# Two-stage feed-forward behind a channel attention: another drain, and the row's maximum taken in the scaling of the scores

## The chip, the cores and the metric

The kernel runs on 1 core of one Trainium2 chip. The metric is the device time of one execution in microseconds; lower is better. The five engines have queues of their own and meet at semaphores: TensorE (PE; its weight loads are listed as PEld), VectorE (DVE), ScalarE (ACT), GpSimd (POOL) and SyncE (SP), which here issues nearly all DMAs.

## What is computed

The reference, cut to what matters (float32, 6016 tokens of 256 channels):

```python
def attn(q, k, v, tau):                      # q, k, v: (1, 6016, 256)
    qn = q / (norm(q, axis=1, keepdims=True) + 1e-06)
    kn = k / (norm(k, axis=1, keepdims=True) + 1e-06)
    s = kn.transpose(0, 2, 1) @ qn / tau     # 256 x 256, over the channels
    s = s - s.max(-1, keepdims=True)
    a = exp(s)
    a /= a.sum(-1, keepdims=True) + 1e-09
    return v @ a

def moe(x, w_in, w_out, a, b):               # 256 -> 2048 -> 256
    h = x @ w_in
    P = a[0] + a[1] * h + a[2] * h**2 + a[3] * h**3
    Q = 1.0 + abs(b[0]) * abs(h) + abs(b[1]) * h**2
    return P / (Q + 1e-06) @ w_out

def moe2(x, w_gate, w_val, w_out):           # 256 -> 1536 -> 256
    gate = 1.0 / (1.0 + exp(-(x @ w_gate)))
    return gate * (x @ w_val) @ w_out

# result: moe2(moe(attn(q, k, v, tau).reshape(6016, 256), ...), ...)
```

## The kernel before

**Attention.** TensorE multiplies k by q over all 6016 tokens into 256 x 256 scores in PSUM (`ps_kq`, line 958), in two halves `c` of 128 rows; meanwhile ScalarE and VectorE sum the squares for the norms. Half 0 is complete one chunk earlier. For each half VectorE then scales the scores out of PSUM by the reciprocal norms (line 746) and takes the row's minimum (line 748), since `k_inv` has its sign turned: the norm of k was multiplied by `neg_tau`. ScalarE takes the exponential with scale -1 and the minimum as bias (lines 523 and 531), TensorE transposes the half (`turn`, line 964), VectorE copies it to `att_t` (line 750), and TensorE multiplies it with `w_in` in tiles (`m_tile`, line 933), which makes M, the product of attention and `w_in`. M is split into a high and a low part, the high one on ScalarE (line 489), the low one on VectorE (line 700). Between these steps ScalarE rounds pieces of the weights (`weights_hi`, line 469, `weights_hi_half`, line 473). TensorE's order there is written out: `turn(0)` stands before the last score matmul, then come two M tiles, `turn(1)`, another M tile, and the first products of block 0, each between waits for low parts of M.

**Blocks.** The 6016 tokens are cut into 16 blocks of 376 columns. Every product is made of three matmuls, high x high, high x low and low x high (`product3`, lines 919 to 921). Each block has 8 pairs of hidden tiles (`hidden`), whose rational function is worked out on ScalarE and VectorE, and whose results `add_y` (lines 1035 to 1037) multiplies with `w_out1` into `acc_y`. Then `y` is split into `y_hi` (ScalarE, line 559) and `y_lo` (VectorE, line 779), and 12 gated tiles follow: `gate_and_value` makes two products, ScalarE the sigmoid (line 548), VectorE the multiplication by the value (line 762, `gated`), ScalarE the high half `s_hi` (line 553), VectorE the low half `s_lo` (line 784), and `add_o` (lines 1074 to 1076) adds six matmuls into `acc_o`. `s_hi` and `s_lo` have two buffers each, for even and odd tiles; the splits of a tile wait by `o_added` until the tile two before it has been added.

**Order.** `slots` gives each engine the same list of 8 slots for a block; the tables `HEAD` and `TAIL` say which gated tiles stand in which slot. Tiles 0 to 7 of a block are worked on in the next block's slots 3 to 7, tiles 8 to 11 in slots 0 to 2 of the block after that. `add_o` comes two tiles behind (`add_o_behind`). The steps 16 (`BLOCKS`) and 17 (`BLOCKS + 1`), here called the drain, have no hidden tiles of their own. In step 16, slot 2 ends the last `add_y`, and slot 3 begins with the wait for `y_lo`. In step 17, slots 0 to 2 hold tiles 8 and 9, tile 10, tile 11, and at the end the last two `add_o`.

Of the kernel before, what the change touches and what calls it, by code (L numbers as in the profile page):

```python
# [20 lines left out]
def attention_rational_gated_kernel(nc, q, k, v, tau, w_in, w_out1, coef_a, coef_b, w_gate, w_val, w_out2, out):  # L21
# [3 lines left out]
    ALU = mybir.AluOpType  # L25
# [10 lines left out]
    PAIRS = T1 // 2  # L36
# [59 lines left out]
    with ExitStack() as ctx:  # L96
        def sb(name, shape, dt=F32):
            return ctx.enter_context(nc.sbuf_tensor(name, shape, dt))
# [21 lines left out]
        s_hi, s_lo = [ys[:, 4 + n, :] for n in range(2)], [ys[:, 6 + n, :] for n in range(2)]  # L120
        g_parts = sb("g_parts", [P, 8, TB], F32R)
        g_hi, g_lo = ([g_parts[:, at + 2 * n:at + 2 * n + 2, :] for n in range(2)] for at in (0, 4))
        KQ_W = KQ_T * C
# [50 lines left out]
        k_norm, k_inv = small[:, 0:2], small[:, 2:4]  # L174
        neg_tau, neg_tau_guard = small[:, 4:5], small[:, 5:6]
        neg_min, row_sum, row_inv = small[:, 6:8], small[:, 8:10], small[:, 10:12]
        consts = sb("consts", [P, 7])
# [103 lines left out]
        def hidden_of(i, j):  # L281

            if is_block(i, 0):
                return first_h[j]
            return acc_o if is_block(i, 1) and j < 4 and j % 2 == 0 else ps_h

        def splits_v(i, first):
# [176 lines left out]
        def _(act):  # L464
# [43 lines left out]
            for n in range(2):  # L508
# [8 lines left out]
            act.wait_ge(coefs_ready, 1)  # L517
            nc.scalar.activation(k_norm, k_norm, ACT.Identity, scale=neg_tau,
                                 bias=neg_tau_guard).then_inc(norms_rooted, 1)
            nc.scalar.preload_act_table_set("natural_log_exp_and_others")  # L520
            weights_hi(2)
            act.wait_ge(scores_ready, 1)
            nc.scalar.activation(att_e[:, 0, :], att[:, 0, :], ACT.Exp, scale=-1.0, bias=neg_min[:, 0:1],
                                 accum_out=row_sum[:, 0:1]).then_inc(exps_ready, 1)
# [5 lines left out]
            act.wait_ge(scores_ready, 2)  # L530
            nc.scalar.activation(att_e[:, 1, :], att[:, 1, :], ACT.Exp, scale=-1.0,
                                 bias=neg_min[:, 1:2]).then_inc(exps_ready, 1)
            split_m(M_SPLITS[0])
# [15 lines left out]

            def split_gated(m, tile):  # L550
                act.wait_ge(gated, tile + 1)
                wait_count(act, o_added, tile + (-1))
                nc.scalar.activation(s_hi[m % 2], sg[m % 2], ACT.Copy).then_inc(s_hi_ready, 1)  # L553

# [51 lines left out]
            def step(i, first, carry, head, tail):  # L606
                if splits_v(i, first):
                    split_v(i)
                for j, now, late, old, gone, early, second, left in slots(i, first, carry, head, tail):
# [54 lines left out]
                    if early is not None:  # L664
                        split_gated(*early)
                    gate_first = is_block(i, 1) and second is not None
# [24 lines left out]
        def _(dve):  # L691
# [20 lines left out]
            def constants():  # L712
                dve.wait_ge(coef_spread, 1)
                nc.vector.tensor_scalar(neg_a[:], ps_coef[:, 0:4], -1.0, None, ALU.mult)
                link(nc.vector.tensor_scalar(abs_b[:], ps_coef[:, 4:6], -1.0, None, ALU.mult))
                nc.vector.tensor_tensor(abs_b[:], abs_b[:], ps_coef[:, 4:6], ALU.max)
                link(nc.vector.tensor_scalar(neg_tau, ps_coef[:, 6:7], -1.0, None, ALU.mult))
                nc.vector.tensor_scalar(neg_tau_guard, neg_tau, 1e-6, None, ALU.mult).then_inc(coefs_ready, 1)

# [21 lines left out]
            for c in range(CC):  # L741
                if c == 0:
                    dve.wait_ge(first_scores, 1)
                else:
                    dve.wait_ge(kq_multiplied, NT)
                link(nc.vector.scalar_tensor_tensor(out=att[:, c, :], in0=ps_kq[:, c, :], scalar=k_inv[:, c:c + 1],
                                                    in1=q_inv, op0=ALU.mult, op1=ALU.mult))
                nc.vector.tensor_reduce(neg_min[:, c:c + 1], att[:, c, :], AX_X, ALU.min).then_inc(scores_ready, 1)
                dve.wait_ge(att_turned, c + 1)
                nc.vector.tensor_copy(att_t[:, :, c * P:(c + 1) * P], ps_attt[c]).then_inc(att_t_ready, 1)  # L750
                if c == 1:
                    split_m(M_SPLITS[0])
                dve.wait_ge(sums_guarded, c + 1)
                nc.vector.reciprocal(row_inv[:, c:c + 1], row_sum[:, c:c + 1]).then_inc(row_inv_ready, 1)
                dve.wait_ge(row_inv_ready, c + 1)
# [24 lines left out]

            def split_gated(m, tile):
                dve.wait_ge(s_hi_ready, tile + 1)
                wait_count(dve, o_added, tile + (-1))
                nc.vector.tensor_tensor(s_lo[m % 2], sg[m % 2], as_f32(s_hi[m % 2]),  # L784
                                        ALU.subtract).then_inc(s_lo_ready, 1)
# [53 lines left out]
            def step(i, first, carry, head, tail):  # L839
                if splits_v(i, first):  # L840
                    split_v(i)
                for j, now, late, old, gone, early, second, left in slots(i, first, carry, head, tail):
# [59 lines left out]
                    if early is not None:  # L902
                        split_gated(*early)
                    if second is not None and not second_ahead(i, j, second):
# [10 lines left out]
        def _(pe):  # L915
# [147 lines left out]
            def add_o(m, tile, block_count, final=False):  # L1063

                n = m % 2
                pe.wait_ge(s_lo_ready, tile + 1)
                if m == 0 and is_block(block_count, 0):
                    pe.wait_ge(horner2, RING[1] - 1)
                    pe.wait_ge(w_lo_ready, len(chunks) + 1)
                elif m == 0:  # L1070
                    wait_count(pe, o_ready, block_count)
                for c in range(CC):
                    l_hi, l_lo = w2_hi[:, m, c * P:(c + 1) * P], w2_lo[:, m, c * P:(c + 1) * P]
                    nc.tensor.matmul(acc_o[:, c, :], l_hi, s_hi[n], start=(m == 0), stop=False)  # L1074
                    nc.tensor.matmul(acc_o[:, c, :], l_hi, s_lo[n], start=False, stop=False)  # L1075
                    last = nc.tensor.matmul(acc_o[:, c, :], l_lo, s_hi[n], start=False, stop=(m == T2 - 1))  # L1076
                    if final and m == T2 - 1 and c == 0:
                        last.then_inc(o_half, 1)
                last.then_inc(o_added, 1)

            def add_o_behind(i, m, tile, tail):

                if m >= 2 or tail:
                    add_o((m - 2) % T2, tile + (-2), i + (-1))
# [26 lines left out]
            def step(i, first, carry, head, tail):  # L1111
                for j, now, late, old, gone, early, second, left in slots(i, first, carry, head, tail):
# [9 lines left out]
                    if is_block(i, 1) and j == 2:  # L1122
                        pe.wait_ge(w_lo_ready, len(chunks))
                    if j == y_split_at(i) + 1 and head:
                        pe.wait_ge(y_lo_ready, i)
                    if j > 0 and early is not None:
                        gate_and_value(*early)
                    if gone is not None and not unsplit(gone):
                        add_y((j - 3) % PAIRS, gone, i)
                    if j > 0 and early is not None:  # L1130
                        add_o_behind(i, *early, tail)
# [37 lines left out]
```

## Time and profile before

| | us |
|---|---|
| median of 3 runs | 1203.7 (1203.58 to 1203.78) |
| the profiled execution | 1203.6 |
| its span | 1201.8 |
| PE busy in the span | 1191.7 (99%) |
| DVE busy | 1063.5 (88%) |
| ACT busy | 882.1 (73%) |
| POOL busy | 254.1 (21%) |

The span is the profiled execution from its first to its last recorded instruction; 1.8 us of the device time lie around it. Matmuls are pipelined: a record of 0.33 us is a matmul's whole way, while the next one starts 0.17 us after it. The granted TensorE clock is full throughout. Times in the timeline are from the start of the span.

### The profile page before, as it was taken

How to read it: one execution, taken by the hardware profiler on the slowest of the kernel's cores; microseconds unless marked ns; L12 is line 12 of the kernel's file. 1: busy time of each engine (PE TensorE's matmuls, PEld its weight loads, DVE VectorE, ACT ScalarE, POOL GpSimd, SP SyncE). 2: the span in 40 equal slices, each digit the busy share in tenths (PEclk: the TensorE clock that was granted, in tenths of full speed). 3: DMA queues.
4: the chain of work that ended last, by engine and by line, in shares of the span. 5: the costliest groups of instructions: out<-in, count | busy, mean ns of one | idle time of the engine just before them, and what ended most of it. 6: DMA issues, size and time to landing. Idle time of an engine off the chain costs nothing.

```text
span 1201.8 us, 19545 instructions
## 1 busy us (share of the span) xinstructions
PE 1191.7 (99%) x6774; PEld 1165.7 (97%) x6774; DVE 1063.5 (88%) x1371; ACT 882.1 (73%) x1269; POOL 254.1 (21%) x152
## 2 busy tenths in 40 slices
PE   9998999999999999999999999999999999999998
PEld 8876999999999999999999999999999999999998
DVE  7799999899989989998998989899898989989843
ACT  6898778687777868777786877778687777768632
POOL 0433212121221212122121212212121211212110
PEclk9999999999999999999999999999999999999999
DMA  9820000000000000000000000000000000000000
GB/s 362 307 66 14 1 14 14 13 13 0 13 13 13 13 13 13 0 13 13 13 13 13 13 0 13 13 13 13 13 13 0 13 13 13 13 0 13 0 14 14
DMA packets 16154, 33.81 MB, mean 28 GB/s; under 512 B 1414, under 2 KB 6790, under 8 KB 16134
## 3 DMA queue, kind: packets, MB, share of 16 engines
q1 hardware_dynamic: 15270, 32.77, 7.6%
q10 hardware_dynamic: 864, 0.79, 0.2%
q8 instruction: 11, 0.18, 0.1%
q14 instruction: 9, 0.07, 0.0%
HBM read 27.39 MB, written 6.16 MB: 28 GB/s over the span
## 4 chain that ended last, share of the span: by engine, by line
PE 91%; DVE 6%; issue 1%; DMA 0%; ACT 0%; SPq 0%; DVEq 0%; ACTq 0%
PE ps L921 17%; PE ps L919 17%; PE ps L920 17%; PE ps L1035 7%; PE ps L1036 7%; PE ps L1037 7%; PE ps L1074 5%; PE ps L1076 5%; PE ps L1075 5%; PE ps L958 3%; PE ps L933 1%; DVE work L891 1%; DVE work L870 1%; DVE work L852 1%; DMA kq<-in_q 0%
## 5 line engine op out<-in xcount | busy, mean ns | idle before, releaser
L457 POOL TENSOR_TENSOR g_parts<-work,g_parts 128x752 fp32r<-128x752 f32 x120 | 218.9, 1824 | 812.9 <-ACT g_parts L646 812.9
L636 ACT ACTIVATE work<-ps,neg_a 128x752 f32<-128x752 f32 x114 | 111.9, 981 | 139.3 <-PE ps L921 82.0
L919 PE MATMUL ps<-v_hi,m_hi 128*128 128x376 f32 x512 | 174.1, 340 | 1.0 <-DVE work L876 0.9
L921 PE MATMUL ps<-v_hi,m_lo 128*128 128x376 f32 x512 | 171.5, 335 | 0.0
L920 PE MATMUL ps<-v_lo,m_hi 128*128 128x376 f32 x512 | 170.5, 333 | 0.0
L1035 PE MATMUL ps<-g_parts,w_hi 128*128 128x376 f32 x480 | 160.6, 335 | 0.0
L1036 PE MATMUL ps<-g_parts,w_hi 128*128 128x376 f32 x480 | 160.0, 333 | 0.0
L1037 PE MATMUL ps<-g_parts,w_lo 128*128 128x376 f32 x480 | 159.4, 332 | 0.0
L762 DVE TENSOR_TENSOR work<-work,ps 128x376 f32<-128x376 f32 x192 | 103.9, 541 | 51.9 <-PE ps L921 39.3
L870 DVE TENSOR_TENSOR work<-work,ps 128x752 f32<-128x752 f32 x120 | 112.2, 935 | 37.7 <-ACT work L639 36.0
L674 ACT ACTIVATE work<-work,consts 128x752 f32<-128x752 int32 x118 | 108.4, 919 | 40.3 <-DVE work L891 40.3
L553 ACT ACTIVATE ys<-work 128x376 fp32r<-128x376 f32 x192 | 98.8, 515 | 44.7 <-PE ps L1076 44.6
L1074 PE MATMUL ps<-ys,w_hi 128*128 128x376 f32 x384 | 129.2, 336 | 0.2 <-DVE ys L784 0.2
L919 PE MATMUL ps<-ys,wg_hi 128*128 128x376 f32 x384 | 127.9, 333 | 0.9 <-DVE ys L779 0.8
L921 PE MATMUL ps<-ys,wv_lo 128*128 128x376 f32 x384 | 128.7, 335 | 0.0
L921 PE MATMUL ps<-ys,wg_lo 128*128 128x376 f32 x384 | 128.5, 335 | 0.0
L1076 PE MATMUL ps<-ys,w_lo 128*128 128x376 f32 x384 | 128.5, 335 | 0.0
L919 PE MATMUL ps<-ys,wv_hi 128*128 128x376 f32 x384 | 127.7, 332 | 0.5 <-DVE work L762 0.5
L920 PE MATMUL ps<-ys,wg_hi 128*128 128x376 f32 x384 | 127.9, 333 | 0.0
L1075 PE MATMUL ps<-ys,w_hi 128*128 128x376 f32 x384 | 127.9, 333 | 0.0
L920 PE MATMUL ps<-ys,wv_hi 128*128 128x376 f32 x384 | 127.8, 333 | 0.0
L564 ACT ACTIVATE work<-work,consts 128x752 f32<-128x752 f32 x118 | 108.9, 922 | 25.0 <-DVE work L852 25.0
(135 smaller groups left out, 2869.8 us busy)
## 6 DMA issues: line engine op xcount, KB each, us to landing
work<-in_v SPq DMA_DIRECT2D x16, 376.0 KB, 3.0
out<-work SPq DMA_DIRECT2D x15, 376.0 KB, 2.3
kq<-in_k SPq DMA_DIRECT2D x9, 512.0 KB, 13.0
kq<-in_q SPq DMA_DIRECT2D x9, 512.0 KB, 14.7
before<-in_moe_w_out SPq DMA_DIRECT2D x5, 512.0 KB, 12.7
before<-in_moe_w_in SPq DMA_DIRECT2D x8, 256.0 KB, 7.9
before<-in_moe_w_gate SPq DMA_DIRECT2D x2, 512.0 KB, 9.4
before<-in_moe_w_val SPq DMA_DIRECT2D x2, 512.0 KB, 6.7
```

The source lines that it names most:

```text
L457: nc.gpsimd.tensor_tensor(g_lo[n], g[n], as_f32(g_hi[n]), ALU.subtract).then_inc(g_lo_ready, 1)
L636: nc.scalar.activation(poly[n], h, ACT.Identity, scale=neg_a[:, 3:4], bias=neg_a[:, 2:3])
L870: nc.vector.tensor_tensor(poly[n], poly[n], hidden_of(i, j), ALU.mult).then_inc(horner1, 1)
L919: nc.tensor.matmul(dst, l_hi, r_hi, start=(begins and n == 0), stop=False)
L920: nc.tensor.matmul(dst, l_hi, r_lo, start=False, stop=False)
L921: last = nc.tensor.matmul(dst, l_lo, r_hi, start=False, stop=(ends and n == len(parts) - 1))
L1035: nc.tensor.matmul(acc_y[:, c, :], l_hi, r_hi, start=(j == 0 and x == 0), stop=False)
L1036: nc.tensor.matmul(acc_y[:, c, :], l_hi, r_lo, start=False, stop=False)
L1037: last = nc.tensor.matmul(acc_y[:, c, :], l_lo, r_hi, start=False, stop=(j == PAIRS - 1 and x == 1))
L1074: nc.tensor.matmul(acc_o[:, c, :], l_hi, s_hi[n], start=(m == 0), stop=False)
L1075: nc.tensor.matmul(acc_o[:, c, :], l_hi, s_lo[n], start=False, stop=False)
L1076: last = nc.tensor.matmul(acc_o[:, c, :], l_lo, s_hi[n], start=False, stop=(m == T2 - 1))
```

## The change

There are two parts.

In the drain, `add_o` of tile 10 of block 14, which stood in step 16 between the products of tiles 0 and 1, stands ahead of the wait for `y_lo`. In step 17 `add_o` of tile 8 stands behind the products of tile 11, in front of that of tile 9. Tiles 10 and 11 of the last block get buffers of their own, `last_hi` and `last_lo`, in `g_parts`, which `add_y` reads up to its end; so their splits wait for the last `y_added` instead of `o_added`.

In the attention, one VectorE instruction scales the scores and takes the row's maximum as its accumulator output; a second one on a single column subtracts that from a PSUM column times zero. The sign of tau isn't turned any more, and the exponentials have no scale.

```diff
         g_parts = sb("g_parts", [P, 8, TB], F32R)
+        last_hi, last_lo = ([g_parts[:, at + n, :] for n in range(2)] for at in (0, 4))
...
+        def last_tiles(i, m):
+
+            return is_block(i, BLOCKS + 1) and m >= T2 - 2
...
-            nc.scalar.activation(k_norm, k_norm, ACT.Identity, scale=neg_tau,
-                                 bias=neg_tau_guard).then_inc(norms_rooted, 1)
+            nc.scalar.activation(k_norm, k_norm, ACT.Identity, scale=tau_all,
+                                 bias=tau_guard).then_inc(norms_rooted, 1)
...
-            nc.scalar.activation(att_e[:, 0, :], att[:, 0, :], ACT.Exp, scale=-1.0, bias=neg_min[:, 0:1],
+            nc.scalar.activation(att_e[:, 0, :], att[:, 0, :], ACT.Exp, bias=neg_max[:, 0:1],
                                  accum_out=row_sum[:, 0:1]).then_inc(exps_ready, 1)
...
-            def split_gated(m, tile):
+            def split_gated(m, tile, last=False):
                 act.wait_ge(gated, tile + 1)
-                wait_count(act, o_added, tile + (-1))
-                nc.scalar.activation(s_hi[m % 2], sg[m % 2], ACT.Copy).then_inc(s_hi_ready, 1)
+                if last:
+                    act.wait_ge(y_added, BLOCKS * PAIRS)
+                else:
+                    wait_count(act, o_added, tile + (-1))
+                nc.scalar.activation((last_hi if last else s_hi)[m % 2], sg[m % 2], ACT.Copy).then_inc(s_hi_ready, 1)
...
-                link(nc.vector.scalar_tensor_tensor(out=att[:, c, :], in0=ps_kq[:, c, :], scalar=k_inv[:, c:c + 1],
-                                                    in1=q_inv, op0=ALU.mult, op1=ALU.mult))
-                nc.vector.tensor_reduce(neg_min[:, c:c + 1], att[:, c, :], AX_X, ALU.min).then_inc(scores_ready, 1)
+                link(nc.vector.tensor_tensor_reduce(out=att[:, c, :], in0=ps_kq[:, c, :], in1=q_inv,
+                                                    scale=k_inv[:, c:c + 1], scalar=-3.0e38, op0=ALU.mult,
+                                                    op1=ALU.max, accum_out=row_max[:, c:c + 1]))
+                nc.vector.scalar_tensor_tensor(out=neg_max[:, c:c + 1], in0=ps_spare[:, 0:1], scalar=0.0,
+                                               in1=row_max[:, c:c + 1], op0=ALU.mult,
+                                               op1=ALU.subtract).then_inc(scores_ready, 1)
...
             def add_o_behind(i, m, tile, tail):
 
+                if is_block(i, BLOCKS) and m == 0 or is_block(i, BLOCKS + 1) and m == T2 - 2:
+                    return
...
+                    if is_block(i, BLOCKS) and j == y_split_at(i) + 1:
+                        add_o(T2 - 2, early[1] - 2, i - 1)
                     if j == y_split_at(i) + 1 and head:
                         pe.wait_ge(y_lo_ready, i)
...
+                    if is_block(i, BLOCKS + 1) and j == 2:
+                        add_o(T2 - 4, early[1] - 3, i - 1)
```

VectorE's `split_gated` is changed like ScalarE's, and `add_o` reads `last_hi` and `last_lo` for the last two tiles.

On TensorE, at the start of slot 3 in step 16, the gate product of tile 0 (lines 919 to 921, `wg`) stood right behind `add_o` of tile 9 (lines 1074 to 1076, `w2`). Before:

```order
L1076 MATMUL ps<-ys,w2_lo 128x376
L919 MATMUL ps<-ys,wg_hi 128x376 [waits sig_ready,y_lo_ready]
L920 MATMUL ps<-ys,wg_hi 128x376
L921 MATMUL ps<-ys,wg_lo 128x376
...
L919 MATMUL ps<-ys,wv_hi 128x376 [waits gated]
...
L1074 MATMUL ps<-ys,w2_hi 128x376 [waits s_lo_ready]
```

Now, where lines 1090 to 1092 are `add_o` and 934 to 936 `product3`:

```order
L1092 MATMUL ps<-ys,w2_lo 128x376
L1090 MATMUL ps<-ys,w2_hi 128x376 [waits s_lo_ready]
...
L934 MATMUL ps<-ys,wg_hi 128x376 [waits sig_ready,y_lo_ready]
L935 MATMUL ps<-ys,wg_hi 128x376
...
L934 MATMUL ps<-ys,wv_hi 128x376 [waits gated]
...
L934 MATMUL ps<-ys,wg_hi 128x376 [waits sig_ready]
```

The six matmuls of one `add_o` moved from behind the value product of tile 0 to ahead of the wait for `y_lo`.

On VectorE, at half 0 of the scores, before:

```order
L740 RECIPROCAL small<-small 128x2 [waits norms_rooted,small_step]
L746 SCALAR_TENSOR_TENSOR work<-ps,small,work 128x256 [waits first_scores,small_step]
L748 TENSOR_REDUCE small<-work 128x1 [waits small_step]
L750 COPY before<-ps 128x2x128 [waits att_turned]
L754 RECIPROCAL small<-small 128x1 [waits sums_guarded]
```

And now, where the first ISA row is the new instruction and the second its accumulator read:

```order
L748 RECIPROCAL small<-small 128x2 [waits norms_rooted,small_step]
L754 ISA work,small<-ps,work,small 128x256 [waits first_scores,small_step]
L754 ISA small 128x1
L757 SCALAR_TENSOR_TENSOR small<-ps,small 128x1 [waits small_step]
L761 COPY before<-ps 128x2x128 [waits att_turned]
```

One instruction on 256 columns is gone, and two on one column have come.

## Rows read from the trace of the kernel before

**Rows 1.** The page's head, and its line on TensorE (busy us, share, instructions).

```profile
span 1201.8 us, 19545 instructions
...
PE 1191.7 (99%) x6774; PEld 1165.7 (97%) x6774; DVE 1063.5 (88%) x1371; ACT 882.1 (73%) x1269; POOL 254.1 (21%) x152
```

**Rows 2.** Waits of TensorE: who for whom, us in total, times, longest.

```profile
PE ps L919 <- DVE ys L779: 0.8, 1, 0.8
...
PE ps L1074 <- DVE ys L784: 0.2, 1, 0.2
```

**Rows 3.** Timeline, TensorE, step 16: start, duration, instruction, [idle before, releaser].

```profile
1157.84 0.34 PE L1076 MATMUL ps<-ys,w_lo 128*128 128x376 f32 x1
1159.00 0.44 PE L919 MATMUL ps<-ys,wg_hi 128*128 128x376 f32 x1 [0.83 <-DVE ys L779]
1159.28 0.33 PE L920 MATMUL ps<-ys,wg_hi 128*128 128x376 f32 x1
...
1161.16 0.34 PE L1074 MATMUL ps<-ys,w_hi 128*128 128x376 f32 x1
...
1162.19 0.34 PE L919 MATMUL ps<-ys,wg_hi 128*128 128x376 f32 x1
```

**Rows 4.** Timeline, VectorE and ScalarE, step 16.

```profile
1153.67 0.55 DVE L784 TENSOR_TENSOR ys<-work,ys 128x376 fp32r<-128x376 f32 x1 [2.62 <-ACT ys L553]
...
1157.17 0.80 ACT L559 ACTIVATE ys<-ps 128x752 fp32r<-128x752 f32 x1 [2.59 <-PE ps L1037]
...
1158.01 0.94 DVE L779 TENSOR_TENSOR ys<-ps,ys 128x752 fp32r<-128x752 f32 x1 [2.27 <-ACT ys L559]
...
1161.43 0.55 DVE L762 TENSOR_TENSOR work<-work,ps 128x376 f32<-128x376 f32 x1 [2.03 <-PE ps L921]
```

**Rows 5.** Timeline, TensorE, the last two `add_o`.

```profile
1197.08 0.34 PE L1076 MATMUL ps<-ys,w_lo 128*128 128x376 f32 x1
1197.63 0.44 PE L1074 MATMUL ps<-ys,w_hi 128*128 128x376 f32 x1 [0.22 <-DVE ys L784]
1197.91 0.33 PE L1075 MATMUL ps<-ys,w_hi 128*128 128x376 f32 x1
```

**Rows 6.** Timeline, VectorE and ScalarE, the last gated tile.

```profile
1195.45 0.55 DVE L762 TENSOR_TENSOR work<-work,ps 128x376 f32<-128x376 f32 x1 [0.97 <-PE ps L921]
1196.48 0.52 ACT L553 ACTIVATE ys<-work 128x376 fp32r<-128x376 f32 x1 [1.64 <-PE ps L1076]
1197.03 0.55 DVE L784 TENSOR_TENSOR ys<-work,ys 128x376 fp32r<-128x376 f32 x1 [1.03 <-ACT ys L553]
```

**Rows 7.** Timeline, all engines, half 0 of the scores.

```profile
43.38 1.75 DVE L738 RECIPROCAL work<-work 128x256 f32<-128x256 f32 x1 [1.44 <-ACT work L513]
...
45.14 1.06 ACT L469 ACTIVATE w_hi<-before 128x1024 fp32r<-128x1024 f32 x1
...
45.37 0.48 DVE L746 SCALAR_TENSOR_TENSOR work<-ps,small,work 128x256 f32<-128x256 f32 x1
45.89 0.42 DVE L748 TENSOR_REDUCE small<-work 128x1 f32<-128x256 f32 x1
46.34 0.51 ACT L523 ACTIVATE work<-work,small 128x256 f32<-128x256 f32 x1
46.76 0.19 ACT L523 ACTIVATION_READ_ACCUMULATOR work<-work,small 128x1 f32 x1
...
46.99 0.20 PEld L964 LDWEIGHTS ps<-ident,work 128*128 128x128 f32 x2 [0.25 <-ACT work L523]
```

**Rows 8.** Line 717, one column out of PSUM: duration ns min/median/max.

```profile
L717 DVE TENSOR_SCALAR small<-ps x1: 150/150/150, 23.2 to 23.2; 128x1 f32<-128x1 f32 x1
```

**Rows 9.** Timeline, all engines, behind half 1 of the scores.

```profile
50.86 0.63 ACT L473 ACTIVATE wv_hi<-before 128x512 fp32r<-128x512 f32 x1 [0.21 <-DMA before<-in_moe_w_val]
...
51.90 0.35 DVE L700 SCALAR_TENSOR_TENSOR m_lo<-ps,small,m_hi 128x128 fp32r<-128x128 f32 x1 [0.81 <-ACT m_hi L489]
...
52.31 0.44 PE L919 MATMUL ps<-v_hi,m_hi 128*128 128x376 f32 x1
```

More of the change, by code:

```diff
@@ L174, in attention_rational_gated_kernel @@
         k_norm, k_inv = small[:, 0:2], small[:, 2:4]
-        neg_tau, neg_tau_guard = small[:, 4:5], small[:, 5:6]
-        neg_min, row_sum, row_inv = small[:, 6:8], small[:, 8:10], small[:, 10:12]
+        tau_all, tau_guard = small[:, 4:5], small[:, 5:6]
+        neg_max, row_sum, row_inv, row_max = small[:, 6:8], small[:, 8:10], small[:, 10:12], small[:, 12:14]
         consts = sb("consts", [P, 7])
@@ L530, in _ @@
             act.wait_ge(scores_ready, 2)
-            nc.scalar.activation(att_e[:, 1, :], att[:, 1, :], ACT.Exp, scale=-1.0,
-                                 bias=neg_min[:, 1:2]).then_inc(exps_ready, 1)
+            nc.scalar.activation(att_e[:, 1, :], att[:, 1, :], ACT.Exp,
+                                 bias=neg_max[:, 1:2]).then_inc(exps_ready, 1)
             split_m(M_SPLITS[0])
@@ L664, in step @@
                     if early is not None:
-                        split_gated(*early)
+                        split_gated(*early, last_tiles(i, early[0]))
                     gate_first = is_block(i, 1) and second is not None
@@ L716, in constants @@
                 nc.vector.tensor_tensor(abs_b[:], abs_b[:], ps_coef[:, 4:6], ALU.max)
-                link(nc.vector.tensor_scalar(neg_tau, ps_coef[:, 6:7], -1.0, None, ALU.mult))
-                nc.vector.tensor_scalar(neg_tau_guard, neg_tau, 1e-6, None, ALU.mult).then_inc(coefs_ready, 1)
+                link(nc.vector.tensor_scalar(tau_all, ps_coef[:, 6:7], 1.0, None, ALU.mult))
+                nc.vector.tensor_scalar(tau_guard, tau_all, 1e-6, None, ALU.mult).then_inc(coefs_ready, 1)
             nc.vector.memset(k_acc, 0.0).then_inc(summed, 1)
@@ L779, in split_y, with split_gated @@
                 nc.vector.tensor_tensor(y_lo, acc_y, as_f32(y_hi), ALU.subtract).then_inc(y_lo_ready, 1)
-            def split_gated(m, tile):
+            def split_gated(m, tile, last=False):
+                hi, lo = (last_hi, last_lo) if last else (s_hi, s_lo)
                 dve.wait_ge(s_hi_ready, tile + 1)
-                wait_count(dve, o_added, tile + (-1))
-                nc.vector.tensor_tensor(s_lo[m % 2], sg[m % 2], as_f32(s_hi[m % 2]),
+                if last:
+                    dve.wait_ge(y_added, BLOCKS * PAIRS)
+                else:
+                    wait_count(dve, o_added, tile + (-1))
+                nc.vector.tensor_tensor(lo[m % 2], sg[m % 2], as_f32(hi[m % 2]),
                                         ALU.subtract).then_inc(s_lo_ready, 1)
@@ L902, in step @@
                     if early is not None:
-                        split_gated(*early)
+                        split_gated(*early, last_tiles(i, early[0]))
                     if second is not None and not second_ahead(i, j, second):
@@ L1071, in add_o @@
                     wait_count(pe, o_ready, block_count)
+                r_hi, r_lo = (last_hi[n], last_lo[n]) if final else (s_hi[n], s_lo[n])
                 for c in range(CC):
                     l_hi, l_lo = w2_hi[:, m, c * P:(c + 1) * P], w2_lo[:, m, c * P:(c + 1) * P]
-                    nc.tensor.matmul(acc_o[:, c, :], l_hi, s_hi[n], start=(m == 0), stop=False)
-                    nc.tensor.matmul(acc_o[:, c, :], l_hi, s_lo[n], start=False, stop=False)
-                    last = nc.tensor.matmul(acc_o[:, c, :], l_lo, s_hi[n], start=False, stop=(m == T2 - 1))
+                    nc.tensor.matmul(acc_o[:, c, :], l_hi, r_hi, start=(m == 0), stop=False)
+                    nc.tensor.matmul(acc_o[:, c, :], l_hi, r_lo, start=False, stop=False)
+                    last = nc.tensor.matmul(acc_o[:, c, :], l_lo, r_hi, start=False, stop=(m == T2 - 1))
                     if final and m == T2 - 1 and c == 0:
```

## The prediction

> **What bounds the kernel now.** I read the profile from the whole to the part. The page's head gives 1201.8 us of span, with TensorE busy for 1191.7 of it [rows 1]; the profiled execution itself took 1203.6, so 1.8 us lie outside the span, and the median of the runs is 1203.7. The reader is to see that only about 10 us of TensorE's time are not matmul at all, and that an edit elsewhere pays only where TensorE waits for it. So the second view is the list of TensorE's waits. Two of its entries lie in the drain: one of 0.8 us for `y_lo` at line 779 and one of 0.2 us for the low half of a gated tile at line 784 [rows 2]. The third view, the timeline around these two waits, shows what they really cost, and the same view around the attention's softmax shows which engine holds which there.
>
> **Drain, first place: `y` of block 15 is split.** TensorE starts the last matmul of `add_o` for tile 9 at 1157.84, and the first matmul of the gate of tile 0 at 1159.00, behind `y_lo` [rows 3]. An undisturbed matmul of this form takes the next one's start 0.17 us later: the six of one `add_o` run from 1161.16 to 1162.19, 1.03 us [rows 3]. Without a wait the gate would start at 1158.01. The wait costs 0.99 us, more than the 0.8 that the list gives it, because the list counts from the modelled end of a matmul and not from the next free slot. Besides, the first matmul behind the wait holds the engine for 0.28 us (1159.00 to 1159.28) and not 0.17, as its weights weren't loaded ahead: 0.11 more. Together 1.10 us.
>
> The change puts six matmuls into this hole, `add_o` of tile 10 of the block before. They then run 1158.01 to 1159.04. `y_lo` is written by an instruction that starts at 1158.01 and takes 0.94 us, behind the high half at 1157.17 [rows 4]; both hang on the last `add_y`, which doesn't move, so `y_lo` is there at 1158.95 to 1159.00, as before. The hole is filled to within 0.04 us, and the six matmuls are missing from their old place behind the value product of tile 0. This gives 1.10 us.
>
> What is late next? The old place was a cover: between the value product of tile 0 and the gate product of tile 1 TensorE had 1.03 us of other work. Now the value product of tile 1 needs `gated` of tile 0 with one gate product (1.03 us) between. The last value matmul of tile 0 starts 0.17 before 1161.16, at 1160.99; VectorE's multiplication (line 762) starts at 1161.43, 0.44 us behind it, and takes 0.55 us [rows 3, 4]. `gated` is thus there 0.44 + 0.55 + about 0.04 = 1.03 us after that matmul's start, and wanted 0.17 + 1.03 = 1.20 us after it. There are 0.17 us to spare, if VectorE is free, which it is, since this block has no hidden tiles of its own. The other queues it passes: ScalarE's copy of `acc_o` stays behind tile 11, which stays where it was, relative to TensorE. Nothing is charged here.
>
> **Drain, second place: the last tile.** Before, the gated tiles 10 and 11 use the buffers of 8 and 9, so the high half of tile 11 waits on ScalarE until `add_o` of tile 9 is done. In the trace the product is multiplied at 1195.45, ready at 1196.00, but the high half starts only at 1196.48 and the low half at 1197.03 [rows 6]. TensorE begins the last matmul of tile 10 at 1197.08 and could begin tile 11 at 1197.25; it begins at 1197.63, and again the first matmul holds it 0.28 us (to 1197.91) [rows 5]. That is 0.38 + 0.11 = 0.49 us lost.
>
> The change moves `add_o` of tile 8 behind the gate and value products of tile 11 and gives tiles 10 and 11 buffers of their own in `g_parts`. The products end one `add_o` (1.03 us) earlier: multiplied 1194.42 to 1194.97, high half 1195.01 to 1195.53, low half 1195.57 to 1196.12, by the durations of [rows 6]. TensorE wants tile 11 at 1197.25. The wait is gone with 1.1 us to spare, and it gives the whole 0.49. The new wait, for all of `y_added`, is for something that was over when the split of `y` began at 1157.17 [rows 4] and costs nothing. Between the products of tiles 10 and 11 the cover is gone in the same way as above, with the same 0.17 us to spare. The low half of tile 10 now follows its product at once: the multiplication is two product groups (2.06 us) before 1194.42, at 1192.36, and 0.55 + 0.52 + 0.55 and two links on, at about 1194.06, the low half is done, before VectorE is wanted for tile 11. The copies and stores behind the last matmul stay as they are.
>
> Drain together: 1.10 + 0.49 = 1.59 us. A rule of the Trainium skill speaks on the 0.11 in both terms: "TensorE: Matmul & The Clock Gate", section "Back-to-back issue gap", gives a warm gap of N/2.4 + 2.5 ns, which is an estimate of 159 ns for 376 columns wherever a matmul stands; by it the two holes would give 1.37. The rows show 171 ns in a run and 280 ns behind a wait, so the measurement decides.
>
> **Attention.** Before, each half of the scores takes two VectorE instructions: a scaling out of PSUM, 0.48 us, and the row's minimum, 0.42 us, 45.37 to 46.31 with the links [rows 7]. Now there is one of 256 columns with a read of its accumulator behind it, and one of a single column for the sign. VectorE has no accumulator read in this trace. The nearest row is ScalarE's, 0.19 us, starting 0.42 us behind its instruction; the lower bound for a VectorE one is an instruction on one column, 0.15 us [rows 7, 8]. The sign change reads a PSUM column: 0.15 us [rows 8]. If the 256 columns go at the scaling's pace, the chain is 0.40 + 0.19 + 0.04 + 0.15 = 0.78 instead of 0.94, so 0.16 us shorter. The upper bound of the unknown instruction is the slowest VectorE row of this size, the reciprocal with 1.75 us [rows 7]; I take the scaling's 0.48, as the operands are the same (PSUM, a column, SBUF).
>
> Who waits for this? The first half does lie on TensorE's path: the exponential's sum is read until 46.95, and TensorE loads the weights of the first transposition at 46.99, having idled 0.25 us for it [rows 7]. But ScalarE is busy until 46.20 with weights (45.14 plus 1.06), so the exponential, at 46.34 now, comes at most 0.14 us earlier. The matmul queue then gives back about 0.1, the reload. And this is lost 5 us on: ScalarE waits at 50.86 for the DMA of a piece of `w_val`, behind it follow the high half of an M tile, its low half on VectorE at 51.90 to 52.25, and TensorE's product that waits for it at 52.31 [rows 9]. That DMA doesn't come earlier. I charge the attention with 0, with ends of 0.14 gain and the price of a slow instruction below.
>
> **The sum.** 1203.6 - 1.59 = 1202.0 for the profiled execution, 1202.1 as a median.
>
> **Rivals.**
> *The attention's gain gets through.* If TensorE isn't really held by that DMA's chain at 52.31, or the piece of `w_val` lands a little earlier, 0.14 us go to the end: 1201.9 to 1202.0. For it: TensorE's idle time for the exponential is in the trace. Against it: [rows 9]. It hardly changes the time.
>
> *The waits are worth only what the list says.* If the start behind a wait is no loss but a slot shown late, the drain gives 0.83 + 0.22 = 1.05 us, and the time is 1202.6. Against it: the starts 0.28 and 0.17 apart are plain in [rows 3, 5]. The same price, some 0.5 us, would come from a hand-over between the two neighbouring tiles that takes 0.25 us more than its slack of 0.17 at both places.
>
> *The fused instruction is slow, and the kernel gets slower.* It is a form that this trace doesn't have. Each half would take TensorE with it: the first transposition has no slack but the 0.16 of the shorter chain [rows 7]. At the reciprocal's 1.75 us a half is late by 1.27 - 0.16 = 1.11 us at the first, and about 1.04 at the second, whose exponential has ScalarE in front of it for 0.1 us. So 2.15 us against 1.59: 1204.2, or 1204.3 as a median. It decides from 1.5 us an instruction on, where both halves eat up the drain's gain; for 0.2% slower it would have to take about 2.7 us.
>
> *The moved tile doesn't fill the hole*, since its low half isn't there. Then the first place gives nothing and the time is 1203.2. Against it: that low half is written from 1153.67 on, in 0.55 us [rows 4], and the six matmuls are wanted at 1158.01.
>
> **How the numbers follow.** A measurement of this kernel can tell about 0.2%, 2.4 us, from no change, so 1201.3 to 1206.1 is "the same". Forecast 1202.1: 0.60. Attention's gain gets through: 0.12. Only the list's worth: 0.14. Slow instruction: 0.09, of which 0.02 beyond 1206.1. Hole not filled: 0.03. Something I don't see, to both sides: 0.02. The range 1201.4 to 1203.0 holds the first three and what the medians of two sittings may differ by, and leaves out the slow instruction and the unfilled hole. Faster by over 0.2% would take 2.4 us, 0.8 more than both holes hold: 0.05. Slower by over 0.2%: 0.03. The same: 0.92.
>
> **What would show it.** In the new profile TensorE's wait for line 779's successor is gone or below 0.1 us, with six matmuls of `add_o` before the gate product of tile 0. The last two `add_o` follow each other 0.17 us apart, reading `g_parts`. From the last matmul of `add_y` of block 15 to the end of the span it is 1.6 us shorter. In the attention the fused instruction reads about 0.48 us and its accumulator read below 0.2, and the starts on TensorE from 52.3 us on are as before. I am wrong if a new wait of the value product for `gated` shows at either place, or if the start of the first gate product of block 1 has moved by over 0.3 us.

## The result, and the profile after

| | us |
|---|---|
| before, median of 22 runs | 1203.71 (1203.44 to 1204.51) |
| changed, median of 22 runs | 1202.26 (1201.69 to 1202.98) |
| ratio | 0.9987, 95% interval 0.9981 to 0.9993 |
| the profiled execution | 1203.6 before, 1202.33 changed |
| its span | 1201.8 before, 1200.3 changed |

The kernel became 1.45 us faster. That is clear of the noise and less than 0.2%. The page's head, and its line on TensorE, as in [rows 1]:

```profile
span 1200.3 us, 19547 instructions
...
PE 1190.7 (99%) x6774; PEld 1165.7 (97%) x6774; DVE 1063.1 (89%) x1373; ACT 881.5 (73%) x1269; POOL 253.9 (21%) x152
```

The list of TensorE's waits (who for whom, us in total, times, longest) is whole here. Both entries of [rows 2], for `y_lo` and for the low half of the last tile, are gone, and nothing has come in the drain. The waits that are left lie in the first 160 us; the last of them, 0.2 us for line 773 in block 1, stands in the trace of before as well. That for the DMA of q comes and goes from one run to the next.

```profile
PE ps L1064 <- DVE work L820: 2.8, 4, 1.0
PE ps L964 <- POOL ones L394: 1.0, 1, 1.0
PE ps L934 <- DVE work L891: 0.8, 1, 0.8
PE ps L973 <- DMA kq<-in_q: 0.7, 1, 0.7
PE ps L948 <- DVE before L761: 0.5, 1, 0.5
PE ps L934 <- DVE work L773: 0.5, 2, 0.3
```

The first place in the drain, on TensorE (start, duration, instruction), which answers to [rows 3]. Line 1092 is `add_o`, line 934 the first matmul of a product:

```profile
1157.85 0.33 PE L1092 MATMUL ps<-ys,w_lo 128*128 128x376 f32 x1
1158.03 0.33 PE L1090 MATMUL ps<-ys,w_hi 128*128 128x376 f32 x1
...
1158.88 0.34 PE L1092 MATMUL ps<-ys,w_lo 128*128 128x376 f32 x1
1159.05 0.41 PE L934 MATMUL ps<-ys,wg_hi 128*128 128x376 f32 x1
1159.30 0.34 PE L935 MATMUL ps<-ys,wg_hi 128*128 128x376 f32 x1
...
1161.19 0.33 PE L934 MATMUL ps<-ys,wg_hi 128*128 128x376 f32 x1
```

From the last matmul of tile 9 to the gate product of tile 1 lie the same 18 matmuls as before. It was 4.35 us (1157.84 to 1162.19 in [rows 3]) and is 3.34 (1157.85 to 1161.19): 1.01 us less. One thing is left over. The first gate matmul holds the engine 0.25 us, not 0.17 (a matmul holds the engine from its own start to the start of the next one). The weight loads at the same place show why:

```profile
1158.54 0.19 PEld L1091 LDWEIGHTS ps<-ys,w_hi 128*128 128x128 f32 x1
1158.72 0.19 PEld L1092 LDWEIGHTS ps<-ys,w_lo 128*128 128x128 f32 x1
1159.02 0.19 PEld L934 LDWEIGHTS ps<-ys,wg_hi 128*128 128x128 f32 x1
1159.13 0.19 PEld L935 LDWEIGHTS ps<-ys,wg_hi 128*128 128x128 f32 x1
```

Call the start that a matmul would have in an undisturbed run, 0.17 us behind the one before, its slot (not to be mixed up with the 8 slots of a step). In such a run each load starts 0.17 us behind the load before, one slot ahead of its matmul; this one should have started at 1158.89. The wait for `y_lo` stands ahead of it, and `y_lo` is written until 1158.96 (the instruction starts at 1158.02 and takes 0.94). So the deadline of this wait was the slot of the weight load, and not that of the matmul.

The end, which answers to [rows 5] and [rows 6], first on TensorE, then on ScalarE and VectorE:

```profile
1196.05 0.34 PE L1092 MATMUL ps<-g_parts,w_lo 128*128 128x376 f32 x1
1196.22 0.34 PE L1090 MATMUL ps<-g_parts,w_hi 128*128 128x376 f32 x1
1196.39 0.34 PE L1091 MATMUL ps<-g_parts,w_hi 128*128 128x376 f32 x1
```

```profile
1193.98 0.52 ACT L561 ACTIVATE g_parts<-work 128x376 fp32r<-128x376 f32 x1 [1.04 <-DVE work L773]
```

```profile
1193.40 0.55 DVE L773 TENSOR_TENSOR work<-work,ps 128x376 f32<-128x376 f32 x1 [0.36 <-PE ps L936]
1194.54 0.55 DVE L799 TENSOR_TENSOR g_parts<-work,g_parts 128x376 fp32r<-128x376 f32 x1 [0.59 <-ACT g_parts L561]
```

The last `add_o` follows the one before it 0.17 us on. Its low half is there at 1195.09, over a microsecond ahead of 1196.22.

The attention, which answers to [rows 7]: all engines, half 0 of the scores.

```profile
45.16 1.06 ACT L474 ACTIVATE w_hi<-before 128x1024 fp32r<-128x1024 f32 x1
...
45.39 0.48 DVE L754 CUSTOM_DVE_ANT_0 work<-ps,work,small 128x256 f32<-128x256 f32 x1
45.80 0.08 DVE L754 DVE_READ_ACCUMULATOR2_ANT small<- 128x1 f32 x1
45.92 0.16 DVE L757 SCALAR_TENSOR_TENSOR small<-ps,small 128x1 f32<-128x1 f32 x1
46.13 0.49 ACT L528 ACTIVATE work<-work,small 128x256 f32<-128x256 f32 x1
46.53 0.18 ACT L528 ACTIVATION_READ_ACCUMULATOR work<-work,small 128x1 f32 x1
...
46.80 0.35 PEld L979 LDWEIGHTS ps<-ident,work 128*128 128x128 f32 x2
...
47.01 0.38 PE L979 MATMUL ps<-ident,work 128*128 128x128 f32 x2
```

The fused instruction takes what the scaling took, 0.48 us, and its accumulator read 0.08. The scores are ready 0.69 us after the start (45.39 to 46.08) instead of 0.94, and the exponential starts 0.21 us earlier (46.13 for 46.34). TensorE's transposition starts at 47.01, and at 47.00 before. Its weight load now stands one slot ahead of it (46.80), where before it came together with it (46.99 in [rows 7]).

### The profile page after: what moved, and what is told of

Same layout as the page of the kernel before. It is cut to its first block, busy times and chain, and to the rows that moved or that the text cites. A ratio compares the mean times of both kernels' runs of the same rounds, so it can differ in the third digit from the quotient of the medians.

```text
span 1200.3 us, 19547 instructions
## 1 busy us (share of the span) xinstructions
PE 1190.7 (99%) x6774; PEld 1165.7 (97%) x6774; DVE 1063.1 (89%) x1373; ACT 881.5 (73%) x1269; POOL 253.9 (21%) x152
## 4 chain that ended last, share of the span: by engine, by line
PE 92%; DVE 6%; issue 1%; DMA 0%; ACT 0%; ACTq 0%; DVEq 0%
PE ps L936 17%; PE ps L934 17%; PE ps L935 17%; PE ps L1050 7%; PE ps L1051 7%; PE ps L1052 7%; PE ps L1090 5%; PE ps L1092 5%; PE ps L1091 5%; PE ps L973 3%; PE ps L948 1%; DVE work L906 1%; DVE work L885 1%; DVE work L867 1%; DVE work L820 0%
## 5 line engine op out<-in xcount | busy, mean ns | idle before, releaser
L1090 PE MATMUL ps<-ys,w_hi 128*128 128x376 f32 x380 | 127.7, 336 | 0.0
L1091 PE MATMUL ps<-ys,w_hi 128*128 128x376 f32 x380 | 126.6, 333 | 0.0
```

The lines of the kernel that those rows point to most:

```text
L1090: nc.tensor.matmul(acc_o[:, c, :], l_hi, r_hi, start=(m == 0), stop=False)
L1091: nc.tensor.matmul(acc_o[:, c, :], l_hi, r_lo, start=False, stop=False)
```

## The experiments

The length of the drain is compared by one number of each trace: from the start of VectorE's `y_lo` instruction in step 16 to the start of the last matmul. It is free of what the start of the kernel does from run to run. Before it is 40.59 us (1158.01 to 1198.60), changed 39.07 (1158.02 to 1197.09), 1.52 less. It repeats well: the trace of the attention's part alone, whose drain is the old one, gives 40.60, and the three other traces with the whole new drain (the changed kernel once more and the two lengthened chains below) give 39.06, 39.07 and 39.07.

### The first place alone

```diff
 # kernel before
+                if is_block(i, BLOCKS) and m == 0:
+                    return
                 if m >= 2 or tail:
                     add_o((m - 2) % T2, tile + (-2), i + (-1))
...
+                    if is_block(i, BLOCKS) and j == y_split_at(i) + 1:
+                        add_o(T2 - 2, early[1] - 2, i - 1)
                     if j == y_split_at(i) + 1 and head:
                         pe.wait_ge(y_lo_ready, i)
```

> The kernel before with the step-16 move alone: add_o of tile 10 ahead of the wait for y_lo. Theory (slots, and the weight load behind the wait): from the last add_o matmul of tile 9 to the gate product of tile 1 it is 3.34 us as in the changed kernel, against 4.35 before, so 1.01 us faster, 1202.7. Rival (the wait is worth what the list of waits says): 0.83 us faster, 1202.9, with some other place that gives it back.

Measured: 1202.72 us (11 runs) beside 1203.69 for the kernel before on the same chip (33 runs), 0.97 less. The ratio is 0.9992, interval 0.9983 to 1.0001, so the medians alone don't settle it. The trace does: the drain is 39.56 us long (1157.93 to 1197.49), 1.03 less. The wait in the list had 0.83 us; the slots are what counts.

### The second place alone, and its two halves

```diff
 # e2: own buffers and the move; e4: own buffers alone; e5: the move alone
+        last_hi, last_lo = ([g_parts[:, at + n, :] for n in range(2)] for at in (0, 4))   # e2, e4
...
+                if is_block(i, BLOCKS + 1) and m == T2 - 2:                                 # e2, e5
+                    return
...
+                    if is_block(i, BLOCKS + 1) and j == 2:                                  # e2, e5
+                        add_o(T2 - 4, early[1] - 3, i - 1)
```

> The kernel before with the step-17 part alone: own buffers for tiles 10 and 11, and add_o of tile 8 behind the products of tile 11. Theory (slots): 0.38 of lost slots and 0.11 of a late weight load go, 0.5 us faster, 1203.2. Rival (list of waits): 0.22 us faster, 1203.5.

> The kernel before with own buffers for the last two gated tiles, and no move of add_o. Theory: the split of tile 11 starts when its product is there and ends at 1197.15 us, 0.1 us before TensorE's slot at 1197.25 but after the slot of its weight load at 1197.08; so the 0.38 go and some 0.1 of the late load stays: 0.4 us faster, 1203.3. Rival (the load doesn't matter, only the matmul's slot): the whole 0.5 us, 1203.2, the same as with the move.

> The kernel before with only the move of add_o of tile 8 behind the products of tile 11, and the old buffers. Theory: the splits of tiles 10 and 11 still wait for the adds of 8 and 9, which now come later or at the same time; the low half of 10 comes 0.4 us too late for its add, that of 11 some 0.2 more: 0.6 us slower than before, 1204.3. Rival (the move is what brings the half microsecond): 0.5 us faster.

| | median | before beside it | ratio, interval | drain | against before |
|---|---|---|---|---|---|
| buffers and move | 1203.18 (11 runs) | 1203.69 | 0.9997 (0.9988 to 1.0006) | 1157.98 to 1198.07, 40.09 | -0.50 |
| buffers alone | 1203.31 (11) | 1203.69 | 0.9997 (0.9988 to 1.0006) | 1158.12 to 1198.27, 40.15 | -0.44 |
| move alone | 1204.28 (11) | 1203.81 | 1.0004 (0.9995 to 1.0013) | 1158.27 to 1199.40, 41.13 | +0.54 |

The medians alone, each with an interval that holds 1, would not settle this; the traces do. The buffers bring nearly all. With the buffers alone TensorE's last matmul of tile 10, and the first of tile 11, with its weight load, stand so:

```profile
1197.19 0.34 PE L1089 MATMUL ps<-g_parts,w_lo 128*128 128x376 f32 x1
1197.30 0.19 PEld L1087 LDWEIGHTS ps<-g_parts,w_hi 128*128 128x128 f32 x1
1197.37 0.38 PE L1087 MATMUL ps<-g_parts,w_hi 128*128 128x376 f32 x1
...
1197.58 0.33 PE L1088 MATMUL ps<-g_parts,w_hi 128*128 128x376 f32 x1
```

The low half is written 1196.70 to 1197.25, before the matmul's slot at 1197.37 and after the load's at 1197.20. The matmul starts in time and still holds the engine 0.21 us instead of 0.17. That is a late load without any wait in the list. The move alone does harm: the add of tile 8, for which the split of tile 10 waits, comes behind one more tile's products, and the multiplication and the split of tile 11 queue up behind tile 10's on VectorE and ScalarE. TensorE now waits for both:

```profile
1196.85 0.44 PE L1074 MATMUL ps<-ys,w_hi 128*128 128x376 f32 x1 [0.22 <-DVE ys L784]
...
1198.45 0.44 PE L1074 MATMUL ps<-ys,w_hi 128*128 128x376 f32 x1 [0.30 <-DVE ys L784]
```

### The residue of 0.08 us

```diff
 # changed kernel; in product3, then in step 16, slot 3
                     nc.tensor.matmul(dst, l_hi, r_hi, start=(begins and n == 0), stop=False)
+                    if lo_wait is not None and n == 0:
+                        pe.wait_ge(y_lo_ready, lo_wait)
                     nc.tensor.matmul(dst, l_hi, r_lo, start=False, stop=False)
...
-                    if j == y_split_at(i) + 1 and head:
+                    if is_block(i, BLOCKS) and j == y_split_at(i) + 1:
+                        pe.wait_ge(y_hi_ready, i)
+                        gate_and_value(*early, lo_wait=i)
+                    elif j == y_split_at(i) + 1 and head:
                         pe.wait_ge(y_lo_ready, i)
```

> The changed kernel, where the gate product of tile 0 in step 16 waits for y_hi alone ahead of its first matmul and for y_lo ahead of its second. Theory (what is late is the weight load, one slot ahead of its matmul, held back by the wait for y_lo): the load starts at its slot at 1158.89 and the first two matmuls are 0.17 us apart instead of 0.25; 0.08 us faster than the changed kernel, some 1202.15. Rival (0.25 is the price of a wait as such): no gain, still 0.25 apart.

```profile
1158.97 0.19 PEld L1094 LDWEIGHTS ps<-ys,w_lo 128*128 128x128 f32 x1
1159.13 0.34 PE L1094 MATMUL ps<-ys,w_lo 128*128 128x376 f32 x1
1159.13 0.19 PEld L934 LDWEIGHTS ps<-ys,wg_hi 128*128 128x128 f32 x1
1159.30 0.34 PE L934 MATMUL ps<-ys,wg_hi 128*128 128x376 f32 x1
...
1159.48 0.34 PE L937 MATMUL ps<-ys,wg_hi 128*128 128x376 f32 x1
```

The load is in its slot, the matmuls are 0.18 us apart, although there is still a wait ahead of each of the first two (what they wait for is there). The drain is 39.01 us (1158.27 to 1197.28), 0.06 less than changed. The median is 1202.11 (11 runs, ratio to before 0.9986, interval 0.9977 to 0.9995), which the runs can't tell from the changed kernel's; the gain is seen in the drain of the trace alone.

A second try on the same point put a spare matmul ahead of the wait.

```diff
                         add_o(T2 - 2, early[1] - 2, i - 1)
+                        spare_products(1)
```

> The changed kernel with one spare product (two passes of 128 columns, 0.22 us) ahead of the wait for y_lo, so that y_lo is there before the weight load's slot. Theory (late load): the first gate matmul starts 0.22 us later and the next one 0.17 behind it instead of 0.25, in all 0.14 us slower than the changed kernel, 1202.4. Rival (price of a wait as such): 0.25 apart still, 0.22 us slower.

There is one run of it, 1202.22 us, with a trace, and the gap between the first two gate matmuls looks like the rival's, 0.26 us:

```profile
1159.17 0.19 PEld L934 LDWEIGHTS ps<-ys,wg_hi 128*128 128x128 f32 x1
1159.20 0.42 PE L934 MATMUL ps<-ys,wg_hi 128*128 128x376 f32 x1
...
1159.46 0.33 PE L935 MATMUL ps<-ys,wg_hi 128*128 128x376 f32 x1
```

But the first of them stands at 1159.20, only 0.03 us behind the start of the spare product's second pass. The two passes start at 1159.06 and 1159.17, 0.11 us apart, and the load starts with the second one, in its slot. From the last matmul of `add_o` (1158.89) to the second gate matmul it is 0.57 us, where two steps of 0.17 and two of 0.11 would be 0.56: nearly nothing is lost. The drain is 39.20 us (1158.03 to 1197.23), 0.13 longer than changed. That is the 0.14 of the theory and not the 0.22 of the rival, though from one trace. Here the gap behind the first gate matmul misleads, and the sum over the place does not.

### The attention

```diff
 # e3: kernel before with the changed attention
-                link(nc.vector.scalar_tensor_tensor(out=att[:, c, :], in0=ps_kq[:, c, :], scalar=k_inv[:, c:c + 1],
...
+                link(nc.vector.tensor_tensor_reduce(out=att[:, c, :], in0=ps_kq[:, c, :], in1=q_inv,
...
 # e6 and e9: changed kernel with one or four more reductions a half
+                for _ in range(4):
+                    link(nc.vector.tensor_reduce(small[:, 14 + c:15 + c], att[:, c, :], AX_X, ALU.max))
```

> The kernel before with the attention's part alone. Theory: the scores' chain is 0.23 us shorter (0.69 for 0.92 us), but TensorE comes to the first transposition by its own order at 47.0 us, so it moves by 0.04 us only and the time stays at 1203.7, within 0.1. Rival (the 0.25 us that TensorE's weight load idled before the transposition were on the path): 0.2 us faster, 1203.5.

Measured: 1203.66 us (11 runs) beside 1203.69; ratio 1.0001, interval 0.9992 to 1.001. So there is no gain that a run shows. In the traces there is a small one: from the first transposition to the first `add_raw_y` matmul it is 19.66 us in the kernel before (47.00 to 66.66) and 19.61 in the changed one (47.01 to 66.62), 0.05 less. It repeats: 19.66 to 19.67 in the four traces with the old attention and no late DMA (before, the first place alone, buffers and move, buffers alone), 19.61 to 19.62 in the three with the new one (changed, the wait for `y_hi`, the spare product). Whether it reaches the end can't be told, since the stretch behind it, from there to `y_lo` in step 16, takes 1091.30 to 1091.42 us from trace to trace. The trace of this run showed something else as well: ScalarE waited 1.10 us for the piece of `w_val`, and TensorE 0.61 us for what comes behind it.

```profile
51.73 0.63 ACT L473 ACTIVATE wv_hi<-before 128x512 fp32r<-128x512 f32 x1 [1.10 <-DMA before<-in_moe_w_val]
...
52.27 0.35 ACT L489 ACTIVATE m_hi<-ps,small 128x128 fp32r<-128x128 f32 x1
...
52.73 0.35 DVE L700 SCALAR_TENSOR_TENSOR m_lo<-ps,small,m_hi 128x128 fp32r<-128x128 f32 x1 [1.47 <-ACT m_hi L489]
...
53.14 0.44 PE L922 MATMUL ps<-v_hi,m_hi 128*128 128x376 f32 x1 [0.61 <-DVE m_lo L700]
```

> The changed kernel with one more reduction of 256 columns, linked, in each half of the scores' chain: 0.46 us longer each, 0.23 longer than the kernel before. Theory of the new trace (the first transposition is held by TensorE's own order with about 0.2 us of slack, and behind it a loop over TensorE, ScalarE and VectorE carries every delay on): the product that started at 52.27 us starts at 52.5, and the kernel is some 0.25 us slower than the changed one, 1202.5. The prediction's step (a DMA holds this product, so that 0.15 us are absorbed): it starts at 52.4, 0.1 us slower.

Measured: 1202.45 us (10 runs, ratio to before 0.999, interval 0.998 to 0.9999), 1.18 below the kernel before beside it, where the changed kernel is 1.45 below its own: 0.27 slower than changed. In the trace VectorE began the scores 0.13 us earlier than in the changed kernel's (45.26 for 45.39), so everything is read against that. Now the exponentials hold the transpositions:

```profile
47.09 0.20 PEld L980 LDWEIGHTS ps<-ident,work 128*128 128x128 f32 x2 [0.45 <-ACT work L528]
...
49.85 0.20 PEld L980 LDWEIGHTS ps<-ident,work 128*128 128x128 f32 x2 [0.21 <-ACT work L536]
...
50.79 0.61 ACT L478 ACTIVATE wv_hi<-before 128x512 fp32r<-128x512 f32 x1
...
51.56 0.37 ACT L494 ACTIVATE m_hi<-ps,small 128x128 fp32r<-128x128 f32 x1 [0.15 <-PE ps L949]
...
52.44 0.44 PE L935 MATMUL ps<-v_hi,m_hi 128*128 128x376 f32 x1
```

The product of 52.27 starts at 52.44, with the 0.13 that is 0.30 us later. ScalarE's split at 51.56 was released by TensorE, not by the load of `w_val` ahead of it, so the delay goes round TensorE, ScalarE, VectorE and TensorE again. The prediction's anchor would have given 0.1.

> The changed kernel with four more linked reductions in each half: 1.84 us longer each. This prices the slow fused instruction of the prediction. Theory: 1.6 us at the first transposition and 1.5 at the second, 3.1 us slower than the changed kernel, 1205.4. If the engines behind absorb it, less than 2 us.

Measured: 1206.25 us (10 runs, ratio 1.002, interval 1.001 to 1.0029), 2.62 above the kernel before, so about 4.1 above the changed one. The trace, whose run took 1204.96, shows the mechanism at the expected size: TensorE waits 1.4 and 1.2 us for the two exponentials, and the product of 52.27 starts at 55.20, 2.93 later (3.02 if one counts that VectorE began 0.09 earlier here, at 45.30). The rest goes with the clock: three of the ten runs had a mean granted clock of 1.000 and took 1204.84 to 1205.19, which is the expected 1205.4 within 0.6; the other seven had 0.998 to 0.999 and took 1206.13 to 1206.83. The profiled run was one of the three, so no row shows where the clock was lower, or that the two waits made it so.

### The late piece of `w_val`

The late DMA in the trace of the attention alone suggested that its landing makes the spread of the changed kernel's runs (1201.69 to 1202.98).

```diff
 # e10: as e8, and
+            split_m(M_SPLITS[1])
             weights_hi_half(EARLY - 1, 0)
-            split_m(M_SPLITS[1])
             weights_hi_half(EARLY - 1, 1)
```

> The changed kernel with the wait for y_hi alone, as in e8, and with ScalarE's split of the second M tile ahead of the first half of the piece of w_val, so that a late DMA of that piece can't hold TensorE (it did for 0.6 us in the record of e3, and not in that of the changed kernel). Theory: the median is 0.1 to 0.2 us below that of the changed kernel (0.08 of it by y_hi), some 1202.1, and runs over 1202.5 become rare. Rival (the spread has another cause): only the 0.08, and the spread as before.

> The changed kernel once more, as the reference for the two beside it. 1202.2 to 1202.3, 1.45 us below the kernel before. In the records TensorE loses 0.08 us at the gate product of tile 0 in step 16 and nothing at the last add_o.

The changed kernel again took 1202.19 us (1201.9 to 1202.72, 11 runs; ratio 0.9987, interval 0.9978 to 0.9996), 1.62 below the kernel before beside it; its drain is 39.06 us. The other took 1202.28 (1201.94 to 1202.76, 11 runs; ratio 0.9988, interval 0.9979 to 0.9997): no gain, and the same spread. Its record has ScalarE idle for 0.97 us ahead of the first split; both halves of `w_val` follow, and the next split starts at 52.82 instead of 52.35 in the changed kernel's. What a late DMA can't hold any more, ScalarE's own order now does, with 0.1 to 0.2 us: from the transposition (47.13) to the first `add_raw_y` (66.92) it is 19.79 us and not 19.61, which takes back more than its drain gives (38.99 us). Where the rest of the spread of 1 us comes from stays open. The traces say only where the profiled runs differ: from the first `add_raw_y`, near 67 us, to `y_lo` they agree within 0.12 us, and in the drain within 0.01 where it is the same, while VectorE began the scores at 45.16 to 45.70.

## Why the prediction held, point by point

Forecast were 1202.1 us, 1.6 less than before, in a range of 1201.4 to 1203.0; measured were 1202.26, 1.45 less.

**The drain, first place: right, mis-sized by 0.09.** 1.10 us were forecast and 1.01 came. The step that failed is the last term, 0.11 for a first matmul without its weights: I took it to be gone as soon as `y_lo` came in time for the matmul, "filled to within 0.04 us". It had to come for the weight load one slot earlier and was 0.13 us late for that; 0.08 stayed. The kernel with the wait for `y_hi` ahead of the first matmul shows it by taking that away. The rule in the Trainium skill ("TensorE: Matmul & The Clock Gate", "Step-by-step: what each phase is for"), that a load is pulled ahead while the matmul before runs, fits these rows, 0.17 us ahead in each. The 159 ns of the prediction, an estimate from the same page's "Back-to-back issue gap", do not fit, since undisturbed runs of matmuls here show 171; the page gives its formula for a single matmul by itself.

**Second place: right.** 0.49 forecast, 0.50 measured by itself. The prediction didn't ask which half of the change gives it: the buffers alone give 0.44, the move alone costs 0.54, and beside the buffers it is worth 0.06, the late load. With the first place alone the sum is 1.03 + 0.50 = 1.53, and the changed drain is 1.52 shorter, so the places don't disturb each other.

**The covers that went.** Between the products of neighbouring tiles without an `add_o`, 0.17 us were forecast to spare. In the changed trace TensorE's value product of tile 1 indeed starts without a wait:

```profile
1161.46 0.55 DVE L773 TENSOR_TENSOR work<-work,ps 128x376 f32<-128x376 f32 x1 [2.04 <-PE ps L936]
...
1162.04 0.34 PE L936 MATMUL ps<-ys,wg_lo 128*128 128x376 f32 x1
1162.06 0.19 PEld L934 LDWEIGHTS ps<-ys,wv_hi 128*128 128x128 f32 x1
1162.22 0.33 PE L934 MATMUL ps<-ys,wv_hi 128*128 128x376 f32 x1
```

But the 0.17 were counted to the matmul, the same slip as above. The multiplication ends at 1162.01, and the load that waits for it has its slot at 1162.04 to 1162.05: it starts at 1162.06, some 0.01 late, and the matmul is in time. So nothing is left to spare. At the second place it is the same: the multiplication ends at 1191.91, the load starts at 1191.96 and the matmul at 1192.12, behind one at 1191.95. No run here made the hand-over longer.

**The attention: right in the sum, wrong in two of its reasons.** The chain became 0.25 us shorter instead of 0.16, as VectorE's accumulator read takes 0.08 us and not ScalarE's 0.19; that is also below the 0.15 that the prediction took for its lower bound. "ScalarE is busy until 46.20" was false: an instruction's record reaches past the start of the next, and the exponential starts at 46.13 though the one ahead reads until 46.22. And "lost 5 us on", at the DMA, isn't what holds TensorE in the undisturbed trace: the gain was never there to be lost, as the transposition starts where TensorE's own score matmuls let it (47.00 and 47.01). Only its late weight load went, worth 0.05 us up to the first `add_raw_y`. The DMA does not hold the split of M in the trace of before either. Where it does hold it, the split starts 0.54 us behind the first piece of `w_val` (51.73 and 52.27 in the trace of the attention alone, 51.00 and 51.54 in the repeated changed kernel's); before, that would be 51.40, and the split started at 51.43, 0.04 behind the end of its M tile. So the mechanism of the DMA exists (0.61 and 0.33 us of TensorE in these two traces), but from run to run. That the 0 came near the 0.05 is luck: the prediction let up to 0.14 reach TensorE and then lost it, and neither took place.

**Rivals.** "Only what the list says" (1.05 us) fell by the first place alone: 1.03 us of drain for 0.83 in the list. "The attention's gain gets through" (0.14) fell, but for the 0.05. "The moved tile doesn't fill the hole" fell with the rows above: its six matmuls stand 0.17 us apart from 1158.03 to 1158.88. The slow instruction fell with its 0.48 us. Its price was near: four reductions more make a half's chain 1.84 us longer than changed, so 1.59 longer than before; by the prediction's way of counting the two halves would lose 1.59 and 1.52, 3.1 us together, and the trace gives 2.9 (52.31 to 55.20). The 1.4 us that seven of its runs took on top, at a lower mean clock, no rival had. The sum by the terms of the trace is 1.01 + 0.50 + 0.05 = 1.56 us; the medians show 1.45 and, for the changed kernel once more, 1.62.

## What to carry to other kernels

Measure a wait by starts and not by the list of waits: the last start before the hole, plus the usual step, against the start behind it, and add what the first instruction behind it holds the engine too long. In these traces a wait in TensorE's queue had to be over by the slot of the weight load, 0.17 us ahead of the matmul's; count the time to spare to that point too. Where only the second matmul of a group needs the late operand, the wait belongs ahead of that one. Before shortening a chain, ask whether the engine at its end has its own work up to that moment: an idle weight load alone doesn't show that the matmul was late.

## What the hardware showed that I had not expected

A reduction as VectorE's accumulator output is nearly free: the product with it takes 0.484 us on 256 columns out of PSUM, as without, and the read 0.084 us, where the reduction by itself took 0.420; the step on one PSUM column takes 0.158 us. A late weight load costs 0.04 to 0.11 us in front of a matmul of 376 columns and needn't show as a wait. And the kernel with two more gaps of TensorE, 1.4 and 1.2 us within 5 us, had a lower mean clock (0.998 to 0.999) in seven of ten runs, which took 1.4 us longer than the other three by their medians. The changed kernel had 1.000 in all of its 33 runs. That the gaps are the cause isn't shown: the kernel before, which doesn't have them, had 0.999 in 5 of the 87 runs beside the experiments, at times like its others (1203.56 to 1204.11).
